# Beta moved to the columns of a triangular system, one product for the queries, and the keys' product with the state in token halves

### What does this kernel compute?

```python
# q, k, v: (4, 8, 768, 48), beta: (4, 8, 768), float32
k_n = k / (np.linalg.norm(k, axis=-1, keepdims=True) + 1e-06)
state = np.zeros((B, H, D, D))
for t in range(S):
    y[:, :, t] = einsum('bhd,bhde->bhe', q[:, :, t], state)
    v_old = einsum('bhde,bhd->bhe', state, k_n[:, :, t])
    state = state + beta[:, :, t, None, None] * einsum('bhd,bhe->bhde', k_n[:, :, t], v[:, :, t] - v_old)
```

### Which lines change?

The second copy of the keys (`kb`) and its transposes go. The gram is taken of the normalised keys alone, and VectorE multiplies by mask and by beta (one column of scalars for a head) in one operation, which is therefore made for each head, not for two. Beta no longer multiplies the values; it goes into the keys of the state update, by one more small VectorE operation on the norms. The product of keys and state is made in two halves of 64 tokens, and the queries' product with the state for both batch rows together, with the target halves of the second row exchanged (the store undoes that).

```diff
-                pool.wait_ge(kn_done, s + 1)
-                nc.gpsimd.tensor_tensor(kb[:, :, :, 0:D], kn[:, :, :, 0:D], per_head(beta[:, s, :]), ALU.mult).then_inc(kb_done, 1)
...
-                nc.gpsimd.tensor_tensor(bv[:]..., vraw[:, s % 2, :]..., betar[:, s, :]..., ALU.mult).then_inc(bv_done, 1)
+                nc.gpsimd.tensor_scalar(bv[:], vraw[:, s % 2, :], RES, None, ALU.mult).then_inc(bv_done, 1)
...
-                for j in range(2 * half, 2 * half + 2):
-                    act.wait_ge(kT_ready, s * 4 + j + 1)
-                    nc.scalar.activation(kqT[:, s % 2, 2 * j:2 * j + 2, 0:2, :], ..., ACT.Copy).then_inc(kT_out, 1)
+                act.wait_ge(kT_ready, s * 2 + half + 1)
+                nc.scalar.activation(kqT[:, s % 2, PAIRS * half:PAIRS * half + PAIRS, 0, :], ..., ACT.Copy).then_inc(kT_out, 1)
...
+                nc.vector.tensor_tensor(nrm[:, 5 + s % 2, :], inv, beta[:, s, :], ALU.mult).then_inc(keys_scaled, 1)
...
                 for hh in range(2):
-                    nc.vector.tensor_tensor(aq[..., h0:h0 + 3:2, :]..., bank[:, gram_bank(s, part, hh), :]..., cf[:, 256:512]..., ALU.mult).then_inc(gram_out, 1)
+                    for a in range(2):
+                        h = H * g + 2 * (a0 + a) + hh
+                        last = nc.vector.scalar_tensor_tensor(aq[:, 0:2 + w:1 + w, h, :], bank[:, gram_bank(s, part, hh), 256 * a:256 * a + 256]...,
+                                                              beta[:, s, h:h + 1], cf[:, 256:512]..., ALU.mult, ALU.mult)
+                    last.then_inc(gram_out, 1)
...
-                    for a in range(2):
-                        for k, src in enumerate((kn, kb)):
-                            last = nc.tensor.transpose(bank[:, kT_bank(s, j), ...], src[:, 2 * j + a]..., ident)
+                for a in range(PAIRS):
+                    last = nc.tensor.transpose(bank[:, kT_bank(s, half), C * a:C * a + C], kn[:, PAIRS * half + a]..., ident)
...
-                            last = mm(bank[:, 6 + g, D * h:D * h + D], kqT[rows, u, PAIRS * g + a, 1, :], st[rows, u, PAIRS * g + a, :], start=True, stop=True)
+                            for half in (slice(0, HALF), slice(HALF, 2 * HALF)):
+                                last = mm(bank[half, 6 + g, D * h:D * h + D], kqT[rows, u, PAIRS * g + a, 0, half], st[rows, u, PAIRS * g + a, :], start=True, stop=True)
...
-            def out_state(s, g):
+            def out_state(s):
...
                 for a in range(PAIRS):
-                    for hh in range(2):
-                        rows = slice(HALF * hh, HALF * hh + D)
-                        mm(bank[rows, 6 + g, C * a:C * a + C], st[rows, s % 2, PAIRS * g + a, :], qT[rows, PAIRS * g + a, :], ...)
+                    for g in range(G):
+                        for hh in range(2):
+                            rows, dst = slice(HALF * hh, HALF * hh + D), HALF * (hh ^ g)
+                            mm(bank[dst:dst + D, 6 + g, C * a:C * a + C], st[rows, s % 2, PAIRS * g + a, :], qT[rows, PAIRS * g + a, :], ...)
...
                 merge_y(t, 4)
-                out_state(t - 1, 0)
+                out_state(t - 1)
                 gram(t + 1, 3)
...
                 base(t + 1, 0)
-                out_state(t - 1, 1)
                 merge_p(t, 5)
```

More of the change, by code:

```diff
@@ L70, in attention @@
         beta = sb("beta", [128, NS, G * H])
-        betar = sb("betar", [128, NS, G * H])
         kraw = sb("kraw", [128, 3, G * DM])
@@ L74, in attention @@
         ksq = sb("ksq", [128, G * DM])
-        nrm = sb("nrm", [128, 5, G * H])
+        nrm = sb("nrm", [128, 7, G * H])
         kn = sb("kn", [128, G * PAIRS, 2, HALF])
-        kb = sb("kb", [128, G * PAIRS, 2, HALF])
         kst = sb("kst", [128, 2, G * H, D])
@@ L81, in attention @@
         bv = sb("bv", [128, G * DM])
-        kqT = sb("kqT", [128, 2, G * PAIRS, 3, 128])
+        kqT = sb("kqT", [128, 2, G * PAIRS, 2, 128])
         qT = sb("qT", [128, G * PAIRS, 128])
@@ L104, in attention @@
         ksq_done, sum_done, root_done, newton, norm_done = (sem(n) for n in ("ksq_done", "sum_done", "root_done", "newton", "norm_done"))
-        kn_done, kb_done, bv_done, kst_done = (sem(n) for n in ("kn_done", "kb_done", "bv_done", "kst_done"))
+        kn_done, keys_scaled, bv_done, kst_done = (sem(n) for n in ("kn_done", "keys_scaled", "bv_done", "kst_done"))
         kT_ready, kT_out, gram_ready, gram_out = (sem(n) for n in ("kT_ready", "kT_out", "gram_ready", "gram_out"))
@@ L127, in kT_bank @@
         def kT_bank(s, j):
-            return 2 + j % 2 if s else (0, 1, 6, 7)[j]
+            return 2 + j if s else j
         def heads(t, g, n=H):
@@ L173, in load_q @@
                 for hh in range(2):
-                    sp.dma_start(kqT[HALF * hh:HALF * hh + D, s % 2, :, 2, :], qt[hh][s].rearrange("d (a t) -> d a t", t=C)).then_inc(q_loaded[s % 2], 16)
+                    sp.dma_start(kqT[HALF * hh:HALF * hh + D, s % 2, :, 1, :], qt[hh][s].rearrange("d (a t) -> d a t", t=C)).then_inc(q_loaded[s % 2], 16)
             def load_qT(s):
@@ L190, in store @@
                     for hh in range(2):
-                        sp.dma_start(xT[tile].rearrange("(a h d) t -> h d a t", h=2, d=D)[hh], yT[HALF * hh:HALF * hh + D, g]).then_inc(xT_stored, 16)
+                        sp.dma_start(xT[tile].rearrange("(a h d) t -> h d a t", h=2, d=D)[hh ^ g], yT[HALF * hh:HALF * hh + D, g]).then_inc(xT_stored, 16)
             load_k(0)
@@ L229, in squares, with normalised @@
                 nc.gpsimd.tensor_tensor(ksq[:], kraw[:, s % 3, :], kraw[:, s % 3, :], ALU.mult).then_inc(ksq_done, 1)
-            def normalised(s, dst):
+            def normalised(s, dst, row):
                 return nc.gpsimd.tensor_tensor(dst, kraw[:, s % 3, :].rearrange("p (a h d) -> p a h d", h=2, d=D),
-                                               per_head(nrm[:, 3 + s % 2, :]), ALU.mult)
+                                               per_head(nrm[:, row + s % 2, :]), ALU.mult)
             def keys(s):
@@ L239, in keys @@
                 if s >= 1:
-                    pool.wait_ge(kT_ready, s * 4)
-                normalised(s, kn[:, :, :, 0:D]).then_inc(kn_done, 1)
-                pool.wait_ge(kn_done, s + 1)
-                nc.gpsimd.tensor_tensor(kb[:, :, :, 0:D], kn[:, :, :, 0:D], per_head(beta[:, s, :]), ALU.mult).then_inc(kb_done, 1)
+                    pool.wait_ge(kT_ready, s * 2)
+                normalised(s, kn[:, :, :, 0:D], 3).then_inc(kn_done, 1)
             def state_keys(s):
@@ L249, in state_keys @@
                     pool.wait_ge(st_ready, (s - 1) * G)
-                normalised(s, kst[:, s % 2].rearrange("p (a h) d -> p a h d", h=2)).then_inc(kst_done, 1)
+                pool.wait_ge(keys_scaled, s + 1)
+                normalised(s, kst[:, s % 2].rearrange("p (a h) d -> p a h d", h=2), 5).then_inc(kst_done, 1)
             def values(s):
@@ L257, in values @@
                     pool.wait_ge(r0s_out, s * G)
-                nc.gpsimd.tensor_tensor(bv[:].rearrange("p (h d) -> p h d", d=D), vraw[:, s % 2, :].rearrange("p (h d) -> p h d", d=D),
-                                        betar[:, s, :].unsqueeze(2).broadcast_to([128, G * H, D]), ALU.mult).then_inc(bv_done, 1)
+                nc.gpsimd.tensor_scalar(bv[:], vraw[:, s % 2, :], RES, None, ALU.mult).then_inc(bv_done, 1)
             def high_part(s, g):
@@ L284, in _ @@
             nc.gpsimd.memset(kn[:, :, :, D:HALF], 0.0).then_inc(pool_set_up, 1)
-            nc.gpsimd.memset(kb[:, :, :, D:HALF], 0.0).then_inc(pool_set_up, 1)
             squares(0)
             nc.gpsimd.memset(st[:], 0.0).then_inc(pool_set_up, 1)
-            pool.wait_ge(beta_loaded, 16)
-            nc.gpsimd.tensor_scalar(betar[:], beta[:], RES, None, ALU.mult).then_inc(pool_set_up, 1)
-            pool.wait_ge(pool_set_up, 4)
+            pool.wait_ge(pool_set_up, 2)
             pool.wait_ge(s_const, 32)
@@ L319, in kT_copy @@
                     act.wait_ge(ks_ready, (s - 1) * G)
-                for j in range(2 * half, 2 * half + 2):
-                    act.wait_ge(kT_ready, s * 4 + j + 1)
-                    nc.scalar.activation(kqT[:, s % 2, 2 * j:2 * j + 2, 0:2, :],
-                                         bank[:, kT_bank(s, j), :].rearrange("p (a k t) -> p a k t", a=2, k=2), ACT.Copy).then_inc(kT_out, 1)
+                act.wait_ge(kT_ready, s * 2 + half + 1)
+                nc.scalar.activation(kqT[:, s % 2, PAIRS * half:PAIRS * half + PAIRS, 0, :],
+                                     bank[:, kT_bank(s, half), :].rearrange("p (a t) -> p a t", t=C), ACT.Copy).then_inc(kT_out, 1)
             def base_copy(s, g):
@@ L429, in inverse_norms @@
                 nc.vector.reciprocal(inv, nrm[:, 2, :]).then_inc(norm_done, 1)
+                dve.wait_ge(norm_done, s + 1)
+                if s == 0:
+                    dve.wait_ge(beta_loaded, 16)
+                nc.vector.tensor_tensor(nrm[:, 5 + s % 2, :], inv, beta[:, s, :], ALU.mult).then_inc(keys_scaled, 1)
```

(45 more changed lines are left out.)

### What does the profiler show before the change?

One profiled execution on the slowest core, in us unless ns is written; L12 is line 12 of the kernel. 1 busy time (PEld: TensorE's weight loads), 2 busy tenths in 40 slices (PEclk: granted clock), 3 DMA queues, 4 the chain that ended last, 5 costly groups with the idle time before them and its releaser, 6 DMA issues. The chain is left out here.

```text
span 1031.6 us, 24856 instructions
## 1 busy us (share of the span) xinstructions
PE 951.0 (92%) x9363; PEld 806.4 (78%) x9364; DVE 577.3 (56%) x1097; ACT 490.1 (48%) x874; POOL 282.2 (27%) x263
## 2 busy tenths in 40 slices
PE   5899999999998899999999999999951799999996
PEld 3688888888887688888888888888840588889886
DVE  6677777777764576545545445454435334544443
ACT  4577777777766465444434444344420223333331
POOL 5766666666661000000000000000000222233332
PEclk9899999999999899999999999999985899999999
DMA  5122232332213696675665756756559886771250
GB/s 147 48 53 81 79 82 80 78 83 79 66 30 91 196 313 244 215 245 183 229 229 198 247 199 211 244 183 229 203 194 390 321 291 252 279 276 37 92 218 13
DMA packets 97276, 178.72 MB, mean 173 GB/s; under 512 B 7866, under 2 KB 66546, under 8 KB 97200
## 3 DMA queue, kind: packets, MB, share of 16 engines
q1 hardware_dynamic: 93968, 170.33, 48.8%
q0 software_dynamic: 2944, 6.75, 2.0%
q10 hardware_dynamic: 288, 0.56, 0.1%
HBM read 111.09 MB, written 68.92 MB: 174 GB/s over the span
## 5 line engine op out<-in xcount | busy, mean ns | idle before, releaser
L974 DVE TENSOR_TENSOR g<-r 128x512 f32<-128x512 f32 x96 | 66.5, 692 | 177.4 <-ACT r L912 177.1
L912 ACT ACTIVATE r<-bank_d 128x512 f32<-128x512 f32 x96 | 57.4, 598 | 211.4 <-PE bank_d L1023 211.4
L1377 POOL MEMSET xg<- 128x393 f32 x1 | 0.4, 428 | 455.3 <-POOLq L767 455.3
L463 DVE TENSOR_TENSOR yh<-bank_a,ch 128x512 f16<-128x512 f32 x144 | 92.5, 683 | 47.6 <-PE bank_a L591 47.4
L1021 PE MATMUL bank_d<-xh,wi_l 128*128 128x512 f32 x288 | 114.9, 399 | 4.1 <-DVE wi_l L956 4.0
L1021 PE MATMUL bank_d<-gh,wo_l 128*128 128x512 f32 x288 | 113.0, 392 | 0.0
L1022 PE MATMUL bank_d<-xl,wi_h 128*128 128x512 f32 x288 | 112.8, 392 | 0.0
L1023 PE MATMUL bank_d<-xh,wi_h 128*128 128x512 f32 x288 | 112.6, 391 | 0.0
L1022 PE MATMUL bank_d<-gl,wo_h 128*128 128x512 f32 x288 | 112.3, 390 | 0.0
L1023 PE MATMUL bank_d<-gh,wo_h 128*128 128x512 f32 x288 | 112.2, 390 | 0.0
L338 ACT ACTIVATE P<-bank_a 128x512 f16<-128x512 f32 x120 | 65.5, 600 | 61.6 <-PE bank_a L609 61.6
(11 more groups left out here) (182 smaller groups left out, 2131.9 us busy)
## 6 DMA issues: line engine op xcount, KB each, us to landing
er<-w SPq DMA_DIRECT2D x48, 512.0 KB, 5.1
w_high<-eh SPq DMA_DIRECT2D x48, 512.0 KB, 2.6
w_low<-el SPq DMA_DIRECT2D x48, 512.0 KB, 3.7
w1h<-w_high SPq DMA_DIRECT2D x8, 1536.0 KB, 6.6
w1l<-w_low SPq DMA_DIRECT2D x8, 1536.0 KB, 10.4
w2h<-w_high SPq DMA_DIRECT2D x8, 1536.0 KB, 14.4
w2l<-w_low SPq DMA_DIRECT2D x8, 1536.0 KB, 18.8
x_rows<-row SPq DMA_DIRECT2D x24, 196.5 KB, 3.3
```

The source lines that it names most:

```text
L463: nc.vector.tensor_tensor(even(heads(yh[:, l - 1], g), l), packed(g, l), even(ch[:, l + 1, :].unsqueeze(1), l).broadcast_to([128, H, C // ...
L912: nc.scalar.activation(r[:, f % 2], bank[:, f % 4, :], ACT.Relu).then_inc(r_done, 1)
L974: nc.vector.tensor_tensor(g[:, f % 2], r[:, f % 2], r[:, f % 2], ALU.mult).then_inc(g_done, 1)
```

### How fast was the old version?

| | |
|---|---|
| time, median of 3 runs (range) | 1032.2 us (1031.87 to 1033.67) |
| the profiled execution's own time, its span | 1033.44 us, 1031.6 us |
| TensorE (PE) busy over the span | 951.0 us, 92% |
| VectorE (DVE) / ScalarE (ACT) / GpSimd (POOL) busy | 577.3 / 490.1 / 282.2 us |
| mean granted TensorE clock | 0.965 |

### What happened to the run time?

Run time went up by 0.65%.

The changed kernel takes 1039.72 us (median of 8 runs, 1036.53 to 1041.40) against 1032.55 us before (8 runs): ratio 1.0065, 95% interval 1.0050 to 1.0079. It is slower by 0.65%, and outside the range that was given. The eight runs of the changed kernel fall in two groups, four from 1036.53 to 1038.21 us and four from 1041.22 to 1041.40, and the profiled one is of the first, so the profiles show 4.04 us of the 7.17 by which the medians differ.

What follows compares the result with a forecast made beforehand. TensorE was taken to set the pace (24.61 of 25 us busy); about 0.2 us gained in each of eleven turns, 2 us, plus about 2.5 us in the start-up, gave 1027.5 us, 8 in 10 between 1017 and 1036 us.

Steps and rivals of the forecast that it cites:

- What TensorE saves is mostly not kept: Loop turn on TensorE: of transposes (about 0.9 us) and query product (about 1.0), only 0.45 and 0.25 to 0.4 us count.
- The keys' product in halves is bound by loading weights, 0 to 0.1 us lost.: Loop turn on TensorE: 16 instructions become 32 of half the columns; weight loading probably bounds both, 0 to 0.1 us lost.
- A gram part takes 1.54 us instead of 1.28, and three of four parts cost, 0.7 us a turn.: VectorE's gram reads in four operations, not two: 0.25 us more a part; two parts cost 0.5 us, a third about 0.2.
- 2.5 us gained in the start-up.: Start-up: GpSimd's second key product and two copies leave the only chain, about 2.5 us gained.
- The strongest way to the other side: Quadrants not overlapping, costlier keys' product, late gram parts: 0.7 us lost a turn, 1037 us; slower by over 0.2%: 0.22.

### Why was the prediction wrong?

The forecast was 1027.5 us, 0.5% faster; the kernel took 1039.72 us, 0.65% slower. The main cause: two new costs on VectorE keep TensorE waiting. From 50 to 300 us TensorE waited 26.5 us for VectorE, and 2.0 in the kernel before. With both costs taken out (the new small operation on the norms moved behind `base`, VectorE's multiplication of the high part of the triangular system by a mask, and the gram read with the mask alone, beta left out), a turn of the loop takes 23.85 us; in the changed kernel it takes 26.15, in the kernel before 25.70. One of the two, an operation of 0.17 us that lets GpSimd start first and makes an untouched multiplication stand still, was not in the forecast at all. Moved behind that multiplication (`base`), with nothing else changed, the kernel took 1024.47 us, not 1039.72, and was 0.9% faster than before (ratio 0.9907). The other, the slower reads of the gram, costs as much or more and was counted at about half; with it alone taken out the dense layer starts 10.5 us earlier than before the change. So either one, taken out alone, turns the attention layer's loss into a gain.

- *What TensorE saves is mostly not kept* (about 0.7 to 0.85 us of 1.9 a turn counted, 0.2 us for a late gram part already off). Wrong in size. The removed transposes and query product are as counted, the keys' product saves too, and without the two new costs of VectorE 1.85 us a turn are kept. The forecast had VectorE's order hold back most of TensorE's savings; with those costs out, most of them came through.
- *The keys' product in halves is bound by loading weights, 0 to 0.1 us lost.* Wrong. It went from 32 instructions in about 2.2 us to 64 in 1.45 us, 23 ns apiece instead of 70. The rows behind this step, 32 narrow instructions in 0.92 us, were of two column halves over all rows; four quadrants of rows and columns went faster than either.
- *A gram part takes 1.54 us instead of 1.28, and three of four parts cost, 0.7 us a turn.* The mechanism was right and the size was not. An operation of 256 columns with a scalar from memory took 478 ns; 1.54 us for four had come from scaling one of 384 columns (553 ns) without such a scalar. A part took 1.66 us. With reads of 512 columns put back (beta left out) the turn fell from 26.15 to 24.67 us, 1.48 us, as much as four times the 0.37 us that a part had grown by; with the small operation moved as well, the same edit was worth 1.17 us, about three times. How many of the four parts count is not shown by this.
- *The new operation on the norms* does not stand in the sum: its price was put at nothing, and no reason was given. That is the step that failed most. Its price is not its 0.17 us but 0.82 to 1.13 us a turn, by which the turn fell when it was moved (24.67 to 23.85 with the gram cost out, 26.15 to 25.02 with it). The base multiplication behind it went from 0.63 to 1.97 us, because GpSimd's key product, which waits for the same reciprocal, now starts 0.05 us ahead of it; before, VectorE was first by 0.16 us. TensorE waits 1.13 us for it. Added to the kernel before, alone and unread, this operation made it 11.3 us slower (1.0101), more than the whole change did; 5.1 us of that came in one early turn in which the granted clock fell to 0.50. Both multiplications read two inputs from SBUF. The Trainium skill, page "SBUF — State Buffer", section "Who interferes with whom", says that the order of issue decides which of two such instructions blocks. With that and a lead of 0.16 us, the price could have been looked for.
- *2.5 us gained in the start-up.* Wrong in sign. The gram reads do begin earlier, at 17.21 us instead of 18.06, with the second key product and two copies gone. But the first merge product of the attention starts at 29.95 us instead of 27.93, since the first step's gram reads, back to back, take 6.36 us instead of 4.88 and the second base multiplication stands still there too (1.97 us).
- *The strongest way to the other side* (1037 us) had quadrants that do not overlap, a keys' product at twice its loads, and late gram reads. Only the last came true, so that the time was near is luck. It is luck in part, too, that the kernel without the small operation's cost (1024.47 us) came near the 1027.5 forecast: savings and gram cost were both counted too small, and the gain in the start-up was not there.

What stays open: why the runs of the changed kernel spread from 1036.53 to 1041.40 us. A drop of TensorE's clock in the second turn (0.66 from 55 to 60 us) is in the one that was profiled, and a longer one is in the trace of the kernel before with the small operation added; no trace was taken of one of its runs above 1041 us. The price of an operation with a scalar from memory was also not split from that of two shorter operations instead of one.

### What carries over to other kernels?

When an instruction on VectorE releases one on GpSimd, and the next on VectorE and that one each read two inputs from SBUF, look at which of them starts first. Here a lead of 0.16 us for VectorE turned into one of 0.05 us for GpSimd, and a multiplication went from 0.63 to 1.97 us. Put the operation that others need directly behind the release, and small ones after it: moving one of 0.17 us took the kernel from 1039.72 to 1024.47 us. Where an engine is nearly full and a change empties it, look next at the in-order engine beside it: here 0.37 us added to each of four VectorE reads came back as 1.17 to 1.48 us a turn. A price for an operation is best taken from a row of the same kind of operand, not by scaling columns alone.

### What did the runs show of the hardware that was not expected?

- A VectorE operation of 16 columns took 0.17 us in the clear and 1.44 us behind a GpSimd product of 768 columns, ending 0.03 us after it; a 1024-column one behind the same product went from 0.63 to 1.97 us.
- Float32 products of 48 rows by 64 columns of weights over four quadrants ran at 23 ns an instruction (64 in 1.45 us); with 128 columns, on two row halves, at about 70.
- GpSimd's product of 768 float32 with a constant took 2128 ns where the one with a second, broadcast tensor had taken 1480. GpSimd then still sat idle for 1.52 us until VectorE released its next operation, so this cost the turn nothing that the traces show.
- 1.7 us of waiting early in the layer was followed by a fall of the granted clock to 0.50, and the turn with it took 29.64 us instead of 24.50.
